# Two x tasks of each segment at one place of the schedule, and later GpSimd LO parts, in an attention plus two MLPs kernel

**Profile.** The page is one execution under the profiler, slowest core; times in us unless marked ns, Lnnn a source line. Parts: engine busy times, 40 slices in busy tenths (PEclk is TensorE's granted clock), DMA queues, the critical chain, the costliest instruction groups (busy, mean ns, idle before and its releaser), DMA issues.

```text
span 779.5 us, 14024 instructions
## 1 busy us (share of the span) xinstructions
PE 767.6 (98%) x5553; PEld 740.9 (95%) x5553; DVE 555.3 (71%) x703; ACT 358.1 (46%) x965; POOL 277.9 (36%) x248
## 2 busy tenths in 40 slices
PE   8999999999999999999999999999999999999997
PEld 7889999999999999999999999999999999899996
DVE  5667989999998899889870168566585564854562
ACT  4777575554664646653554567451133110511113
POOL 6666932447832548552462422454000000000000
PEclk9999999999999999999999999999999999999999
DMA  8991420141400335102000223140022000220003
GB/s 173 281 286 47 105 61 2 31 102 36 112 17 4 92 68 132 32 1 62 1 32 1 82 85 108 57 139 0 2 82 82 1 1 20 85 58 2 1 1 81
DMA packets 53289, 49.95 MB, mean 64 GB/s; under 512 B 23553, under 2 KB 44833, under 8 KB 52457
## 3 DMA queue, kind: packets, MB, share of 16 engines
q1 hardware_dynamic: 50788, 48.47, 23.2%
q10 hardware_dynamic: 2436, 0.60, 0.4%
HBM read 37.70 MB, written 11.21 MB: 63 GB/s over the span
## 4 chain that ended last, share of the span: by engine, by line
PE 85%; DVE 3%; POOL 3%; DMA 3%; ACT 3%; issue 1%; SPq 1%; DVEq 0%; ACTq 0%; POOLq 0%
PE PS L796 26%; PE PS L798 25%; PE PS L797 25%; PE PS L838 2%; PE PS L1043 2%; DMA out<-late 1%; DMA v_tok<-v 1%; PE PS L821 1%; DMA qk<-q 1%; POOL G L2214 1%; PE PS L829 1%; ACT qkT L1269 1%; DVE tmp L1575 1%; POOL vd L2159 1%; DVE sc L1584 1%
## 5 line engine op out<-in xcount | busy, mean ns | idle before, releaser
L2214 POOL TENSOR_TENSOR G<-g,G 128x288 fp32r<-128x288 f32 x128 | 148.3, 1159 | 219.2 <-ACT G L1313 218.9
L796 PE MATMUL PS<-G,WO 128*128 128x288 f32 x512 | 155.0, 303 | 1.1 <-POOL G L2214 0.8
L797 PE MATMUL PS<-G,WO 128*128 128x288 f32 x512 | 151.0, 295 | 0.0
L798 PE MATMUL PS<-G,WO 128*128 128x288 f32 x512 | 150.7, 294 | 0.0
L796 PE MATMUL PS<-XS,WI 128*128 128x288 f32 x480 | 145.6, 303 | 0.0
L797 PE MATMUL PS<-XS,WI 128*128 128x288 f32 x480 | 141.5, 295 | 0.0
L798 PE MATMUL PS<-XS,WI 128*128 128x288 f32 x480 | 141.3, 294 | 0.0
L1308 ACT ACTIVATE PS<-PS 128x288 f32<-128x288 f32 x128 | 50.9, 398 | 127.1 <-PE PS L798 113.7
L796 PEld LDWEIGHTS PS<-G,WO 128*128 128x128 f32 x512 | 96.1, 188 | 3.6 <-POOL G L2214 1.7
L797 PEld LDWEIGHTS PS<-G,WO 128*128 128x128 f32 x512 | 96.8, 189 | 0.0
L798 PEld LDWEIGHTS PS<-G,WO 128*128 128x128 f32 x512 | 96.5, 189 | 0.0
(11 more groups left out here) (236 smaller groups left out, 1579.7 us busy)
## 6 DMA issues: line engine op xcount, KB each, us to landing
x_scratch<-x2s SPq DMA_DIRECT2D x8, 576.0 KB, 5.3
late<-x_scratch SPq DMA_DIRECT2D x12, 384.0 KB, 4.1
out<-late SPq DMA_DIRECT2D x15, 256.0 KB
qk<-q SPq DMA_DIRECT2D x6, 576.0 KB, 5.3
qk<-k SPq DMA_DIRECT2D x3, 1152.0 KB, 9.8
vb<-v SPq DMA_DIRECT2D x3, 1152.0 KB, 7.6
WOr<-moe_w_out SPq DMA_DIRECT2D x6, 512.0 KB, 7.3
WIr<-moe_w SPq DMA_DIRECT2D x19, 128.0 KB, 2.3
```

Source lines behind the costliest of these rows:

```text
L796: mm(dst, wt(HI), xt_(HI), start=first, stop=False, skip_group_check=onto)
L797: mm(dst, wt(HI), xt_(LO), start=False, stop=False, skip_group_check=onto)
L798: return mm(dst, wt(LO), xt_(HI), start=False, stop=last, skip_group_check=onto)
L2214: Q.tensor_tensor(G[:, s % NGR, LO], g32[:, s % 2], G[:, s % NGR, HI].bitcast(f32), ALU.subtract).then_inc(g_ready, 1)
```

**Timings so far.**

| | before |
|---|---|
| median of 3 runs | 780.31 us (778.97 to 780.73) |
| time of the profiled execution, its span | 781.28 us, 779.5 us |
| TensorE busy | 767.6 us, 98% of the span, granted clock 0.999 |
| VectorE, ScalarE, GpSimd busy | 71%, 46%, 36% |
| longest wait of TensorE, inside the first MLP | 0.8 us, for a LO part by GpSimd |
| LO part of a square on GpSimd, 128 of them | 1159 ns each on the mean |

**Computes.**

```python
out_d = sm_attn(q_d, k_d, v_d)                       # pooled by 4
out_up = np.repeat(out_d, factor, axis=2)
mask = np.abs(pos[:, None] - pos[None, :]) < factor  # band
out_local = softmax(where(mask, scale * q @ k.T, -1e9)) @ v
x = (out_up + out_local).transpose(0, 2, 1, 3).reshape(2304, 512)
h = np.maximum(x @ w_in, 0.0); x = (h * h) @ w_out                   # 512 -> 2048 -> 512
h = np.maximum(np.maximum(x @ w1, x @ w2), x @ w3); return h @ w_out2  # 512 -> 768 -> 512
```

**Patch.** The table of the x tasks' places changes, and GpSimd takes the LO parts by a plan of its own. Tasks 0 and 1 of a segment, and tasks 3 and 4, now have the same place (before, they lay one to four places apart); tasks 2 and 5 are at the same place as before or one place later, but for one that is two places later. GpSimd makes the LO parts of tasks 0 and 3 at the place of their transposes, as before, and those of the others two places later; two places later is often behind the LO part of the next square. Amounts of work, tiles and operations stay the same.

```diff
-    X_AT = {1: [(1, 12, 2), (1, 13, 0), (1, 13, 2), (2, 8, 2), (2, 9, 0), (2, 9, 2)],
-            2: [(3, 11, 0), (3, 11, 3), (3, 12, 2), (4, 5, 3), (4, 6, 1), (4, 6, 3)],
-            3: [(5, 12, 3), (5, 13, 3), (5, 14, 3), (6, 9, 1), (6, 10, 1), (6, 11, 1)]}
+    X_AT = {1: [(1, 13, 0), (1, 13, 0), (1, 13, 3), (2, 9, 0), (2, 9, 0), (2, 9, 3)],
+            2: [(3, 11, 3), (3, 11, 3), (3, 12, 2), (4, 6, 1), (4, 6, 1), (4, 7, 0)],
+            3: [(5, 13, 3), (5, 13, 3), (5, 14, 3), (6, 10, 1), (6, 10, 1), (6, 11, 1)]}
+    X_LO_LATER = (0, 2, 2)
...
+    X_LO_PLAN = {}
+    for b in range(1, NB):
+        for t, (n, f, place) in enumerate(X_AT[b]):
+            at = PLACES * (NF * n + f) + place + X_LO_LATER[t % X0]
+            X_LO_PLAN.setdefault(divmod(at, PLACES), []).append((b, t))
...
             def x_lo_parts(s, place):
-                for b, task in PLAN.get((s, place), []):
-                    if task[0] == "x":
-                        x_lo_part(b, task[1])
+                for b, t in X_LO_PLAN.get((s, place), []):
+                    x_lo_part(b, t)
```

**Outcome.** The edit cost 0.52% of the run time.

| | before | after |
|---|---|---|
| median | 779.62 us (6 runs, 778.80 to 780.73) | 783.98 us (6 runs, 782.11 to 785.43) |
| ratio | | 1.0052 (95% interval 1.0039 to 1.0064) |
| profiled execution, its span | 781.28 us, 779.5 us | 783.51 us, 781.8 us |
| TensorE busy | 767.6 us | 767.7 us |
| GpSimd busy | 277.9 us | 278.7 us |

The account below looks back on a forecast made before the run. The prediction took TensorE, busy for 98% of the span, to set the time; -0.7 us for joined transposes and waits of +1.5 and +0.5 us summed to +1.3 us. It forecast 781.4 us, range 779.3 to 783.2.

Parts of the forecast that it names:

- the sum of +1.3 us: Whole kernel: -0.7 us from joined transposes, +1.5 us waiting ahead of segment 3's first chunk, +0.5 us ahead of segment 1's.
- the burst on ScalarE: Paired x tasks, 1.90 us each on ScalarE: the square behind a pair comes about 1.9 us later than behind one.

**Why the prediction was wrong, though it named the wait.**

The kernel was forecast at 781.4 us (779.3 to 783.2), 1.1 us over the 780.31 us known then, with no measurable change as the likeliest outcome; it measured 783.98 us beside 779.62 us, 0.52% slower.

**The main cause.** Ahead of segment 3's first chunk TensorE waits 2.7 us for the LO part of the third x task, and in part of the runs the mean granted clock is lower too, 0.997, which goes with some 2 us more. The LO part could be made from 394.1 us on, but GpSimd's new order puts it behind the second task's LO part and the last square's, both of which take twice their time beside a busy VectorE, and it begins at 397.5. With the three tasks ahead of that chunk put back, the kernel took 780.78 us beside 780.44 us; with these three alone changed, it took 784.78 us beside 780.36 us. The other five groups of tasks cost nothing that can be measured.

**The wait was forecast, its size was not.** The prediction gave this wait 1.5 us: ScalarE ends the last square at 396.4 us, GpSimd makes that square's LO part in 1.16 us, the mean of 128 of them, then the third task's in up to 1.91 us, and is done at about 399, where `up` wants it at 397.5. (By these terms it would be done at 399.5, a wait of 2.0 us; and the sum of +1.3 us gives 781.6 us, not 781.4.) From the end of the square to the end of the third task's LO part it had 2.6 us; it took 4.35 us, from 395.28 to 399.63. The square's LO part took 1.91 us and the third task's 2.10 us, and both stood behind the second task's LO part, which the prediction took as out of the way and which ended only at 395.7. `up` wanted the part 1.7 us behind the square, not 1.1, which gave 0.6 us back.

The parts were long because VectorE was at work beside GpSimd all the time. With VectorE left idle there they took 0.8 and 1.0 us and the wait was 0.2 us. A mean over the kernel mixes the parts made beside such work with others; the prediction had rows of this very place, with 1.91 us in them, and used that size for one part of the chain alone. The Trainium skill, "SBUF — State Buffer", section "Who interferes with whom", states that a VectorE instruction with two inputs in SBUF contends with a GpSimd instruction that reads SBUF. The trace agrees: the multiplications and additions on VectorE have two such inputs, and with these back to back on VectorE the second and third task's LO parts took 2.1 us, where the same parts took 1.0 us alone. A busy VectorE did not always lengthen GpSimd's part. In the kernel after, an LO part at 160.14 us, beside VectorE's reductions, which have one input, took 1.01 us. And the first task's LO part ahead of segment 3's first chunk, which began just as VectorE went from a multiplication to an addition, took 1.01 us, while that addition took 2.19 us in place of 1.34 (start, duration):

```profile
389.33 1.01 POOL L2155 TENSOR_TENSOR XS<-x,XS 128x384 fp32r<-128x384 f32 x1 [1.11 <-ACT XS L1309]
```

```profile
389.36 2.19 DVE L1643 TENSOR_TENSOR qk<-qk,tmp 128x1152 f32<-128x1152 f32 x1
```

**The term that was missing is the clock.** The sum held the wait and nothing behind it. With the three tasks alone changed in the kernel before, and so the same wait of 2.7 us, nine of twelve runs had a mean granted clock of 0.997 or 0.998 and a median of 785.19 us; the three of 0.999 or 1.000 had 783.10 us, which is the kernel before's 780.36 us and the wait alone. With the third LO part made twice, and the wait so lengthened to 4.8 us, the granted clock fell to 0.50, 1.2 GHz, right behind it, for some 3 us, and 1.65 us were lost. That the low clock of the changed kernel's slower half comes in the same place is argued from this and not shown: both traces with a wait of 2.7 us are of runs at 0.999, and show no fall behind it. Why the same wait goes with a lower clock in some runs and not in others was not shown either.

**Two small terms were wrong.** Joining two groups of transposes was to save 0.12 us each, 0.7 us in all, an estimate that no run bears out: a group of six costs 0.67 us and a group of three 0.33 us, so there was nothing to save. Ahead of segment 1's first chunk 0.5 us of waiting for a square's LO part was forecast; TensorE waited for none from 100 to 460 us. In sum, -0.7 + 1.5 + 0.5 was in truth 0 + 2.7 + 0, and some 2 us that go with the clock in half of the runs or more.

**Neither half of the change alone did it.** The joined places with the LO parts made at once gave no wait for such a part (781.19 us beside 780.44 us), so the burst on ScalarE, which the prediction named as what the change adds, was not enough; the later LO parts with the old places gave a wait of 1.3 us (781.66 us). The later parts put the third one behind the last square. The pair on ScalarE makes that square later: it ended 0.5 us before `up` began, and with the old places 1.5 us before.

**What to carry to other kernels.**

When a part with a deadline is moved behind another in an engine's order, follow that order to the deadline with the durations of that very place, not with the mean of the group: where VectorE ran two-input instructions back to back beside GpSimd they were twice as long here. A schedule that repeats over the segments must be followed through the tightest of them; here one group of three tasks in six carried the whole loss. And price a wait of the matrix engine at more than its own length, since the clock may fall behind it, as it did here behind 4.8 us.

**What the runs showed of the hardware that was not expected.**

A wait of 2.7 us once in 780 us, with segment 3's first three tasks alone changed in the kernel before, went with a lower mean granted clock in nine of twelve runs (0.997 or 0.998), and these took about 2 us more, near the length of the wait itself. By the trace with the wait lengthened to 4.8 us this is, most likely, a fall of the clock behind the wait; at 2.7 us no trace caught one.

The clock can fall in the opening of the kernel too, where the change does nothing. In one run of the changed kernel with segment 3's first three tasks put back, which took 788.11 us, TensorE was busy for 3.53 of the 4 us from 18 us on and for 3.06 of the 4 us from 22 us on, and its granted clock was 0.50 to 0.53 from 26 to 42 us. This is the stretch in windows of 20 us (stretch, its length, busy time and instructions of TensorE, its weight loads, VectorE, ScalarE and GpSimd, TensorE's granted clock, the busy share of the DMA engines, GB/s):

```profile
20.00:40.00 20.00, 19.06 (x159) 17.28 (x157) 9.34 (x19) 9.70 (x36) 8.88 (x8) 0.66 0.96 268
40.00:60.00 20.00, 19.35 (x157) 18.12 (x156) 9.34 (x14) 15.53 (x50) 10.91 (x10) 0.92 0.98 272
```

The partial idling does not explain it alone: in the trace of the kernel before TensorE was busy for 3.55 and 3.05 us in the same two stretches, and its clock stayed at 1.00. What made the difference was not found. This run lay some 7.5 us over the others of its kernel. One run of the kernel before had 787.51 us at a mean clock of 0.989; it left no trace, so that it fell in the same place is a guess.
